# Attention steps taken two at a time on TensorE, a third place for transposed probabilities, and bias tables made by three engines

### What is the reference?

```python
def _attn_ref(q, k, v, n_global, n_local):          # q, k, v: (2, 8, 768, 64); n_global 8, n_local 96
    B, H, S, D = q.shape
    scores = 1.0 / np.sqrt(D) * np.matmul(q, k.transpose(0, 1, 3, 2))
    pos = np.arange(S)
    rel = pos[:, None] - pos[None, :]
    is_global = pos[None, :] < int(n_global)
    is_local = (rel >= 0) & (rel < int(n_local))
    dist = np.where(is_global & ~is_local, float(n_local), np.abs(rel).astype(np.float32))
    slopes = 2.0 ** (-8.0 * (np.arange(H, dtype=np.float32) + 1) / H)
    scores = scores - slopes[:, None, None] * dist[None, :, :]
    scores = np.where(is_global | is_local, scores, -1000000000.0)
    a = np.exp(scores - np.max(scores, axis=-1, keepdims=True))
    a = a / (np.sum(a, axis=-1, keepdims=True) + 1e-09)
    return np.matmul(a, v).astype(np.float32)

def _moe_ref(x, w_in, w_out, g_ln):                 # 1536 tokens, 512 -> 1024 -> 512
    h = x @ w_in
    e = np.exp(h - np.max(h, axis=-1, keepdims=True))
    solu = h * (e / (np.sum(e, axis=-1, keepdims=True) + 1e-09))
    mu = np.mean(solu, axis=-1, keepdims=True)
    var = np.mean((solu - mu) ** 2, axis=-1, keepdims=True)
    return ((solu - mu) / np.sqrt(var + 1e-06) * g_ln) @ w_out

def _moe2_ref(x, w_in, w_out, alpha):               # 1536 tokens, 512 -> 2048 -> 512
    h = x @ w_in
    return (np.maximum(h, 0.0) + alpha * np.minimum(h, 0.0)) @ w_out
```

### What does the change do?

TensorE now takes steps m and m+1 together: both scores, transposes of m-2, values of m-4 and m-3, transposes of m-1. VectorE's list follows the same pairs. The transposed probabilities `pT` have three places instead of two. The bias of a head is now a single product of one distance table (which holds the mask) and the head's slope: heads 0 to 3 are made by ScalarE, 4 and 5 by GpSimd, 6 and 7 by VectorE. The warm-up transposes between the first steps are 8 and 16 instead of 8, 16 and 8. All of `up(0, 0)` comes after the last scores, and the weight splits on GpSimd move to other steps.

```diff
--- before.py
+++ after.py
@@ -78,7 +78,7 @@
 
     WARM_UP = 24
 
-    WARM_STEP = (8, 16, 8)
+    WARM_STEP = (8, 16)
 
     NEWTON = 3
     STAT = 5 + 2 * NEWTON
@@ -159,7 +159,7 @@
         vw = at("vw", M2 + 32768, [P, DEEP, TILES, 2, P])
         pr = at("pr", M2, [P, 2 * PR * PLACE])
 
-        pT = at("pT", XH + 16384, [P, 2, 2, 2, 2, P])
+        pT = [at(f"pT{n}", off, [P, 2, 2, 2, P]) for n, off in enumerate((XH + 16384, XH + 20480, M2 + 28672))]
         TW = 2 * WIN
         rel_i = at("rel_i", XH + 12288, [P, 2, TW], i32)
         far = at("far", XH + 12288 + 2688, [P, TW])
@@ -193,16 +193,15 @@
         ops = [banks[2][:, n, 0:2 * P].rearrange("p (e n) -> p e n", e=2) for n in range(2)]
 
         def sps(m, e, j):
-
-            bank = banks[3 if m % 2 and m < STEPS - 1 else 0]
+            bank = banks[3 if m % 2 else 0]
             return bank[:, j, WIN * e:WIN * (e + 1)]
 
-        hps = [banks[n][:, :, :].rearrange("p a n -> p (a n)") for n in (3, 0)]
+        hps = [banks[n][:, :, :].rearrange("p a n -> p (a n)") for n in (0, 3)]
         trps = [banks[1][:, n, :] for n in range(2)]
         x2ps = [banks[2][:, n, :] for n in range(2)]
         g_sps, g_ptps = ([banks[b][:, n, 0:S // 2] for n in range(2)] for b in (0, 1))
         g_ops = banks[2][:, 0, 0:P]
-        gps = [banks[n][:, w, :] for n in (3, 0) for w in range(2)]
+        gps = [banks[n][:, w, :] for n in (0, 3) for w in range(2)]
         ops2 = [banks[1 + n // 2][:, n % 2, :] for n in range(CTILES)]
 
         lim_in, vec_in = sem("lim_in"), sem("vec_in")
@@ -221,7 +220,9 @@
                                                       sem("g_x_ready"))
         iota_done, ident_ready = sem("iota_done"), sem("ident_ready")
         zeros_ready, pt_zeros_ready = sem("zeros_ready"), sem("pt_zeros_ready")
-        tab_step, bias_made, sums_set = sem("tab_step"), sem("bias_made"), sem("sums_set")
+        tab_step, sums_set = sem("tab_step"), sem("sums_set")
+
+        tab_ready, bias_act, bias_pool, bias_dve = sem("tab_ready"), sem("bias_act"), sem("bias_pool"), sem("bias_dve")
         glob_ready = sem("glob_ready")
         s_done, max_done, exp_done = sem("s_done"), sem("max_done"), sem("exp_done")
         den_ready, inv_ready, pn_ready = sem("den_ready"), sem("inv_ready"), sem("pn_ready")
@@ -248,6 +249,12 @@
         def regions(u):
 
             return kT[:, u % DEEP, REG:].rearrange("p (r c) -> p r c", c=REG)
+
+        def slope(h):
+
+            return 2.0 ** (-8.0 * (h + 1) / H) / SCALE
+
+        dist = tab[:, 2, :]
 
         def window(n, j):
 
@@ -360,8 +367,10 @@
             nc.gpsimd.iota(rel_i[one, 1, WIN + BEFORE[0] + GLOB:TW], pattern=[[1, HALF]], base=0,
                            channel_multiplier=0).then_inc(iota_done, 1)
 
-
-            pool.wait_ge(bias_made, 1)
+            pool.wait_ge(tab_ready, 1)
+            for h in (4, 5):
+                last = nc.gpsimd.tensor_scalar(bias[:, h, :], dist, -slope(h), 1.0, ALU.mult, ALU.mult)
+            last.then_inc(bias_pool, 1)
             nc.gpsimd.iota(g_key_i[:, :], pattern=[[1, S]], base=0, channel_multiplier=0).then_inc(g_iota_done, 1)
             nc.gpsimd.iota(g_part_i[:, :], pattern=[[1, 1]], base=0, channel_multiplier=1).then_inc(g_iota_done, 1)
 
@@ -416,8 +425,8 @@
                 last.then_inc(pn_ready, 1)
 
 
-            IN_AT = {5: 0, 7: 1, 9: 2, 11: 3, 13: 4, 14: 5, 16: 6, 17: 7}
-            X_AT = {19: 0, 20: 1}
+            IN_AT = {4: 0, 5: 1, 7: 2, 9: 3, 11: 4, 13: 5, 15: 6, 17: 7}
+            X_AT = {19: 0, 21: 1}
             for m in range(STEPS):
                 normalise(m)
                 if m in IN_AT:
@@ -475,7 +484,7 @@
                 if m == 0:
                     pe.wait_ge(pt_zeros_ready, 1)
 
-                wait(pe, max_done, 4 * (m if m == STEPS - 1 else m - 1))
+                wait(pe, max_done, 4 * (m - 1))
                 for e in range(2):
                     i = i0 + e
                     for c in range(2):
@@ -518,7 +527,7 @@
                         for j in range(2):
                             last = nc.tensor.matmul(ops[m % 2][D * j:D * (j + 1), e, :],
                                                     vw[0:ROWS, par, i, j, D * h:D * (h + 1)],
-                                                    pT[0:ROWS, m % 2, e, j, h, :], start=(h == 0), stop=(h == 1))
+                                                    pT[m % 3][0:ROWS, e, j, h, :], start=(h == 0), stop=(h == 1))
                 last.then_inc(pv_done, 1)
 
             def general_pair(u):
@@ -605,30 +614,33 @@
                 with pe.Fori(0, PAIRS) as u:
                     general_pair(u)
 
-            for m in range(STEPS):
+
+            for m in range(0, STEPS, 2):
                 scores(m)
+                scores(m + 1)
+                if m < 2 * len(WARM_STEP):
+                    keep_busy(WARM_STEP[m // 2])
+                if m >= LAG_T:
+                    transposes(m - LAG_T)
                 if m >= LAG_V:
                     values(m - LAG_V)
-                elif m > 0:
-                    keep_busy(WARM_STEP[m - 1])
+                    values(m + 1 - LAG_V)
                 if m >= LAG_T:
-                    transposes(m - LAG_T)
-                if m == STEPS - 2:
-
-                    pe.wait_ge(max_done, 4 * m)
-                    pe.wait_ge(wi_ready, 2 * KD)
-                    up(0, 0, parts=range(0, 2))
-                if m == STEPS - 1:
-                    up(0, 0, parts=range(2, 4))
+                    transposes(m + 1 - LAG_T)
+            pe.wait_ge(wi_ready, 2 * KD)
+
+            pe.wait_ge(max_done, 4 * (STEPS - 1))
+            up(0, 0, parts=range(0, 2))
+            transposes(STEPS - 2)
             values(STEPS - 4)
-            transposes(STEPS - 2)
+            values(STEPS - 3)
+            up(0, 0, parts=range(2, 4))
+            transposes(STEPS - 1)
             pe.wait_ge(max_done, 4 * STEPS)
             up(0, 1, parts=range(0, 2))
-            values(STEPS - 3)
-            transposes(STEPS - 1)
-            up(0, 1, parts=range(2, 4))
             values(STEPS - 2)
             values(STEPS - 1)
+            up(0, 1, parts=range(2, 4))
 
 
             pe.wait_ge(p0_evac, STEPS)
@@ -712,9 +724,10 @@
                 last.then_inc(exp_done, 1)
 
             def evac_p0(m):
-                wait(act, pv_done, m - 1)
+
+                wait(act, pv_done, m - 2)
                 act.wait_ge(t_done, m + 1)
-                nc.scalar.activation(pT[0:FIRST_ROWS, m % 2, :, :, :, 0:HALF], ptps[0][0:FIRST_ROWS, :, :, :, :],
+                nc.scalar.activation(pT[m % 3][0:FIRST_ROWS, :, :, :, 0:HALF], ptps[0][0:FIRST_ROWS, :, :, :, :],
                                      ACT.Copy)\
                     .then_inc(p0_evac, 1)
 
@@ -774,15 +787,21 @@
                               k[0, :, 2 * P * m:2 * P * (m + 1)].rearrange("p (t n) -> p t n", n=P))\
                    .then_inc(first_in[m], 16)
 
-            nc.scalar.activation(pT[:, :, :, :, :, 0:HALF].rearrange("p a e j h n -> p (a e j h) n"),
-                                 ident[:, 0:1].to_broadcast([P, 16, HALF]), ACT.Copy, scale=0.0)\
-                .then_inc(pt_zeros_ready, 1)
+            for t in pT:
+                last = nc.scalar.activation(t[:, :, :, :, 0:HALF].rearrange("p e j h n -> p (e j h) n"),
+                                            ident[:, 0:1].to_broadcast([P, 8, HALF]), ACT.Copy, scale=0.0)
+            last.then_inc(pt_zeros_ready, 1)
             glob_keys(0)
             act.wait_ge(route_ready, 1)
             general = act.value_load(route[0:1, 0:1], min_val=0, max_val=1)
             with act.If(general == 1):
                 with act.Fori(0, PAIRS) as u:
                     general_pair(u)
+            act.wait_ge(tab_ready, 1)
+            for h in range(4):
+                last = nc.scalar.activation(bias[:, h, :], dist, ACT.Copy, scale=-slope(h))
+                if h % 2:
+                    last.then_inc(bias_act, 1)
             def b_exp(g, t):
                 act.wait_ge(nmx_ready, 2 * g + t + 1)
 
@@ -812,16 +831,16 @@
                                          x2ps[m].rearrange("p (k n) -> p k n", k=2), ACT.Copy).then_inc(x2_evac, 1)
 
             for m in range(STEPS):
-                if m % PER_PAIR == PER_PAIR - 1 and m + 1 < STEPS:
-                    glob_keys((m + 1) // PER_PAIR)
+                if m % PER_PAIR == 1 and m + PER_PAIR - 1 < STEPS:
+                    glob_keys(m // PER_PAIR + 1)
                 exps(2 * m)
                 exps(2 * m + 1)
                 if m >= LAG_T:
                     evac_p0(m - LAG_T)
+            evac_p0(STEPS - 2)
             evac_x(STEPS - 4)
+            evac_x(STEPS - 3)
             b_exp(0, 0)
-            evac_p0(STEPS - 2)
-            evac_x(STEPS - 3)
             evac_p0(STEPS - 1)
             b_ln(0, 0)
             evac_x(STEPS - 2)
@@ -976,29 +995,33 @@
 
             def tables():
 
```

(59 more changed lines are left out.)

### What does the profiler show before the change?

How to read it: one execution, slowest core, us unless ns; L and a number is a source line. 1 busy time by engine, 2 the same in 40 slices (tenths; PEclk the granted TensorE clock), 3 DMA queues, 4 the chain that set the end, 5 groups by cost and what they waited for, 6 DMA issues and landing times.

```text
span 491.6 us, 8561 instructions
## 1 busy us (share of the span) xinstructions
PE 483.9 (98%) x3320; PEld 412.7 (84%) x3320; DVE 259.6 (53%) x690; ACT 142.8 (29%) x363; POOL 181.8 (37%) x256
## 2 busy tenths in 40 slices
PE   8999999999999999999999999999999999999997
PEld 7778877889999999989888888888888888888885
DVE  7989976676757575761543443344334333433340
ACT  4878873424323232331111111121111112111112
POOL 4689996999991303034999100000000000000000
PEclk9999999999999999999999999999999999999999
DMA  6887651330000000461000000020000002000002
GB/s 193 258 226 223 174 186 45 141 117 2 1 0 1 1 1 1 147 227 55 0 1 0 2 0 0 1 85 1 0 1 0 0 2 86 1 0 2 0 0 87
DMA packets 17212, 27.92 MB, mean 57 GB/s; under 512 B 1489, under 2 KB 8209, under 8 KB 17169
## 3 DMA queue, kind: packets, MB, share of 16 engines
q1 hardware_dynamic: 16352, 26.95, 17.2%
q10 hardware_dynamic: 816, 0.39, 0.3%
HBM read 24.20 MB, written 3.15 MB: 56 GB/s over the span
## 4 chain that ended last, share of the span: by engine, by line
PE 85%; DVE 5%; POOL 5%; ACT 3%; issue 2%; DVEq 0%; ACTq 0%; POOLq 0%
PE bank L680 27%; PE bank L662 26%; PE bank L560 12%; PE bank L587 12%; POOL pr L414 3%; PE bank L519 2%; ACT pr L709 2%; PE bank L502 2%; PE bank L572 2%; PE bank L485 1%; PE bank L600 1%; POOL wil L375 1%; DVE sb L1005 1%; DVE den L1013 1%; DVE stats L1073 1%
## 5 line engine op out<-in xcount | busy, mean ns | idle before, releaser
L1153 DVE TENSOR_SCALAR gw<-bank,acol 128x512 f32<-128x512 f32 x48 | 36.0, 750 | 158.5 <-PE bank L662 158.5
L861 ACT ACTIVATE gh<-gw 128x512 fp32r<-128x512 f32 x48 | 30.4, 633 | 216.3 <-DVE gw L1155 216.3
L662 PE MATMUL bank<-xh,w1h 128*128 128x512 f32 x192 | 74.9, 390 | 0.0
L662 PE MATMUL bank<-xh,w1l 128*128 128x512 f32 x192 | 74.7, 389 | 0.0
L662 PE MATMUL bank<-xl,w1h 128*128 128x512 f32 x192 | 74.7, 389 | 0.0
L680 PE MATMUL bank<-w2h,gh 128*128 128x512 f32 x192 | 74.7, 389 | 0.0
L680 PE MATMUL bank<-w2l,gh 128*128 128x512 f32 x192 | 74.7, 389 | 0.0
L680 PE MATMUL bank<-w2h,gl 128*128 128x512 f32 x192 | 74.7, 389 | 0.0
L587 PE MATMUL bank<-lnh,woh 128*128 128x256 f32 x192 | 54.4, 283 | 0.2 <-issue 0.2
L587 PE MATMUL bank<-lnh,wol 128*128 128x256 f32 x192 | 54.3, 283 | 0.0
L587 PE MATMUL bank<-lnl,woh 128*128 128x256 f32 x192 | 54.3, 283 | 0.0
(11 more groups left out here) (99 smaller groups left out, 816.3 us busy)
## 6 DMA issues: line engine op xcount, KB each, us to landing
w_raw<-in_moe_w_in SPq DMA_DIRECT2D x4, 1024.0 KB, 7.6
w_raw<-in_moe_w_out SPq DMA_DIRECT2D x4, 1024.0 KB, 9.5
vw<-in_v SPq DMA_DIRECT2D x8, 384.0 KB
out<-ostg SPq DMA_DIRECT2D x12, 256.0 KB, 2.1
qT<-in_q SPq DMA_DIRECT2D x7, 384.0 KB, 4.1
kT<-in_k SPq DMA_DIRECT2D x7, 384.0 KB, 5.0
wi_raw<-in_moe_w_in SPq DMA_DIRECT2D x4, 512.0 KB, 4.5
wo_raw<-in_moe_w_out SPq DMA_DIRECT2D x4, 512.0 KB, 4.6
```

Of the source, the lines that this page charges most:

```text
L662: last = nc.tensor.matmul(gps[n % 4], w[:, q, kk, P * c:P * (c + 1)], x, start=(kk == 0 and w is w1h and x is hi), stop=(kk == KD - 1 and ...
L861: nc.scalar.activation(gh[n % GRING][:, :], gw[:, n % 2, :], ACT.Copy).then_inc(gh_ready, 1)
L1153: nc.vector.tensor_scalar(dst, src, 0.0, acol[:, f:f + 1], ALU.min, ALU.mult).then_inc(gneg_done, 1)
```

### How fast was the old version?

| what | value |
|---|---|
| median of 3 runs | 493.42 us (493.39 to 493.88) |
| profiled execution | 493.41 us, span 491.6 us |
| TensorE (PE) busy | 483.9 us, 98% of the span |
| VectorE (DVE) busy | 259.6 us, 53% |
| ScalarE (ACT) busy | 142.8 us, 29% |
| GpSimd (POOL) busy | 181.8 us, 37% |
| granted TensorE clock | full in all 40 slices |
| stretch 25 to 45 us: busy | PE 19.63, DVE 18.13, ACT 16.15, POOL 17.51 of 20 us |
| stretch 45 to 65 us: busy | PE 20.00, DVE 18.09, ACT 17.05, POOL 19.24 of 20 us |
| stretch 250 to 491 us: busy | PE 238.47, DVE 88.56, ACT 33.50, POOL 21.83 of 241 us |

### What happened to the run time?

About level: a run takes 0.34% more time than it did.

The changed kernel takes 495.01 us (median of 7 runs, 494.95 to 496.03) against 493.40 us before in the same session: ratio 1.0034, interval 1.0024 to 1.0044. It is slower, by about 1.6 us.

The account below looks back on a forecast made before the run. TensorE was taken to bound from 71 us on, with TensorE, VectorE and GpSimd nearly level before. Earlier `up` 2, less attention behind it 2.8, minus a 1 us wait: about 4 us less, 489.5 us, range 487.2 to 492.4.

Parts of the forecast that it names:

- VectorE stays near 2.6 us a step: Attention steps before the first `up`: VectorE's time per step stays near 2.6 us, though it loses six of eight bias products.
- The first `up` at about 69 us: End of the path up to the first MLP matmul: `up` starts 1 to 3 us earlier than at 71.03 us.
- TensorE's own saving: Two scores or two values in a row: 0.3 to 0.4 us less per pair, at most 4 us in 12 pairs.
- The first steps close up: First attention steps: VectorE no longer waits for a step's exponentials before the next maxima; no separate size given.
- The part behind `up`: After the first `up`: 2.8 us less attention work left, against a new wait of about 1 us at the layer norm.
- The strongest way to the other side: Idle TensorE between first pairs and in-order waits stretch attention 5 us: `up` at 76, time 495 us; slower given 0.09.

### Why was the prediction wrong?

I forecast 489.5 us, 4 us faster; the kernel took 495.0 us and became 1.6 us slower.

**The main cause: a 128x5 instruction of VectorE was held by GpSimd once in ten of the twelve pairs of steps.** Shown. The sum that precedes the reciprocal takes 0.16 us when free. In seven pairs it met, early, the subtraction with which GpSimd splits the MLP's weights and inputs, took 0.94 to 0.95 us, and ended within 0.03 us of that subtraction; in three more it was held for 0.62 to 0.65 us. Before, it took over 0.5 us in only two of 24 steps. This made VectorE's list 5.80 us in five of the nine pairs from step 6 on, while TensorE needs 5.22: from the scores of step 6 to the first MLP matmul (`up`) TensorE was idle for 4.7 us, 3.6 of them for a copy at the end of VectorE's list, against 0.7 us before. With only this instruction replaced by a RECIPROCAL of the same size, which GpSimd did not hold (the 1e-9 that the sum adds is left out), that idle time fell to 1.3 us, the pair from 5.80 to 5.22 us and the time to 491.25 us, 0.55% below the kernel before instead of 0.34% above it. With GpSimd's subtraction of the weights cut in two and VectorE untouched, the instruction fell to 0.43 us, the pair to 5.47 us, and the time to 493.47 us, 0.1% below the kernel before. No run put the splits back at their old steps, so it stays open whether the order in pairs or the new places of the splits brought the meetings about.

The page "SBUF — State Buffer" of the Trainium skill, in "Who interferes with whom", says that a VectorE `tensor_scalar` in a 2-port mode contends with GpSimd for a shared pair of ports, and that the one that issues second is blocked for the whole instruction of the other. The trace agrees: the held instruction ended at 56.72 and 62.53 us, the subtractions at 56.70 and 62.50. Which mode the instruction ran in, no run here shows.

**The step that failed: "VectorE stays near 2.6 us a step".** It became 2.90, of which VectorE is busy 2.75. I took about the old step's busy time over (18.1 of 20 us, or 2.5 us of a step of 2.77) and asked only what the change takes from VectorE, not what runs beside it. VectorE's own work was not the mistake: with the held instruction replaced, VectorE is busy 4.74 us in a pair of 5.22 us, 2.37 a step. The term that was missing is the hold, 0.95 - 0.16 = 0.79 us a pair. The warning stood in the chain of the kernel before, where the same instruction took 1.20 us once (32.13 to 33.33) while GpSimd's subtraction ran from 32.03 to 33.30. There the meetings were rare (two of 24 over 0.5 us), and TensorE set the pace at 2.77 us, so that freeing the instruction in the kernel before gained only 1.1 us.

**"The first `up` at about 69 us": it came at 74.3 us.** This is nearly the whole error, 5.3 of 5.5 us. TensorE's own saving was right: 5.22 us a pair where it needs no wait, against 2 x 2.77 = 5.54, is 0.32 us, and I had said 0.3 to 0.4. At that pace the nine pairs from step 6 on would have brought `up` at 68.9 us (21.93 + 9 x 5.22); they took 52.4 us, five of them at the 5.80 us of VectorE's list. Without the hold `up` came at 70.5 us, so 69 was too early even so: one wait of 1.1 us for GpSimd, which has two splits in succession there, is left in that run (1.0 us in the changed kernel), and I had not counted it.

**"The first steps close up": little of it is shown.** Scores of step 6 came at 21.93 against 23.04 us, 1.1 us earlier. I had put this on VectorE, which has fewer bias products to make and waits less. But up to there TensorE was idle for 1.7 us, against 1.5 before; it is ahead because it had less to do, and the eight warm-up transposes that the change leaves out are 1.1 us of that. No run separates the two.

**The part behind `up` was right.** I forecast 2.8 us less attention work and a new wait of about 1 us, together -1.8. From the first `up` to the first transposes of the layer norm it took 18.66 us against 20.51, -1.85, with a new wait of 0.93 us for the layer norm.

**The strongest way to the other side named the right time (495 us) but the wrong mechanism.** That the time agrees is chance. I put it on idle TensorE between the first pairs and on waits of coupled lists. Idle time between the first pairs grew by only 0.2 us. TensorE did wait for VectorE's copy, 0.5 us a pair, but the order of the list was not the cause: with the copy moved ahead the wait only changed its name, to one for GpSimd's normalisation, and the pair took 5.9 us.

**What the change is worth by itself.** With the held instruction replaced in both kernels on the same chip, the changed one took 491.25 us and the one before 492.79. So the change as a whole gains 1.5 us; with the hold in both kernels it lost 1.6, so the hold costs about 3 us more in the new order than in the old. No run separates the pairs from the third place, the bias tables and the moved splits.

### What carries over to other kernels?

When a change moves one engine's list, look for the small instructions whose time in the trace varies (0.16 to 1.20 us for the same shape), and for what the neighbour engine does at that moment: a new order can turn a rare collision into one in every round. Here a wait on an engine whose list was full did not go away by reordering the list, but by shortening it. By the ratios to the kernel before (1.0034 for the changed kernel, 0.9945 and 0.999 with the repairs), a form of one instruction that is not held was worth about 4.4 us and shorter pieces on GpSimd about 2.2, both more than the 1.5 us of the change itself.

### What did the runs show of the hardware?

- In these runs a VectorE TENSOR_SCALAR of 128x5 that met a GpSimd instruction ended 0.02 to 0.03 us behind it: a TENSOR_TENSOR (56.72 against 56.70 us), a CAST (0.65 us at 22.71, to 23.36, against 23.34, though its record starts 0.02 us ahead of the CAST's), and, with the subtraction in halves, a TENSOR_SCALAR (57.97 against 57.94). A RECIPROCAL of the same size took 0.18 to 0.19 us in the middle of a TENSOR_TENSOR.
- Two scores or two values in a row save TensorE about 0.15 us each: from start to start 1.30 us for two scores against 2 x 0.73, and 1.90 for two values against 2 x 1.02.
- The granted clock may or may not fall after the same wait. In the changed kernel TensorE waited 1.07 us before its transposes at 15.33 us, and the clock stayed at 1.00. With the subtraction in halves it waited 1.06 us at 15.31, and the mean from 10 to 20 us was 0.83: the next two scores took 2.48 us in place of 1.37, with 0.50 granted from 16.4 to 18.6 us, the lower level of 1.2 GHz. With the copy first it fell twice (0.83 from 10 to 20 us, 0.68 from 30 to 35 us, there after a wait of 1.49 us), and the two scores took 2.52 and 2.33 us.
